# Spreading the attention steps singly between the steps of the first layer

## The edit

The lists of attention steps are cut finer. The two halves of the scores get an entry each, and so do carry, state, and the two halves of the values; the gates and the first part of finish are laid to the new entries of the values. `att` then has 27 entries instead of 21, spread over the same 29 layer steps. No instruction is added or taken away, and the order of the attention steps among themselves changes in that the first gate of the next chunk stands between the halves of the values.

```diff
@@ -75,9 +75,9 @@
     att = [[("gate", 0, 0)], [("gate", 0, 1), ("prepare", 1)], [("pack", 0, 0), ("pack", 0, 1)]]
     for c in range(CPB):
         more, later = c + 1 < CPB, c + 2 < CPB
-        att += [[("scores", c, 0), ("scores", c, 1)], [("carry", c), ("state", c)],
-                [("values", c, 0), ("values", c, 1)] + more * [("gate", c + 1, 0)],
-                more * [("gate", c + 1, 1)] + [("finish", c, 0)],
+        att += [[("scores", c, 0)], [("scores", c, 1)], [("carry", c)], [("state", c)],
+                [("values", c, 0)] + more * [("gate", c + 1, 0)],
+                [("values", c, 1)] + more * [("gate", c + 1, 1)] + [("finish", c, 0)],
                 [("finish", c, 1)] + more * [("pack", c + 1, 0)],
                 [("finish", c, 2)] + more * [("pack", c + 1, 1)] + later * [("prepare", c + 2)]]
```

## The program it belongs to

```python
def _attn_ref(q, k, v, i_gate, f_gate, o_gate):      # B, H, S, D = 4, 8, 768, 40
    ...
    for t in range(S):
        kt, vt, qt = (k[:, :, t], v[:, :, t], q[:, :, t])
        m_new = np.maximum(f_gate[:, :, t] + m, i_gate[:, :, t])
        f_stab = np.exp(f_gate[:, :, t] + m - m_new)
        i_stab = np.exp(i_gate[:, :, t] - m_new)
        m = m_new
        C = f_stab[:, :, None, None] * C + i_stab[:, :, None, None] * np.einsum('bhd,bhe->bhde', vt, kt)
        n = f_stab[:, :, None] * n + i_stab[:, :, None] * kt
        h_tilde = np.einsum('bhde,bhe->bhd', C, qt)
        denom = np.maximum(np.abs(np.einsum('bhd,bhd->bh', n, qt)[:, :, None]), 1.0)
        y[:, :, t] = h_tilde / (1.0 + np.exp(-o_gate[:, :, t])) / denom
...
def _moe_ref(x, w_in, w_out, alpha):                 # 3072 x 320, 2048 hidden
    h = x @ w_in
    g = np.maximum(h, 0.0) + alpha * np.minimum(h, 0.0)
    return (g @ w_out).astype(np.float32)

def _moe2_ref(x, w1, w2, w3, w_out):                 # 3072 x 320, 768 hidden
    h = np.maximum(np.maximum(x @ w1, x @ w2), x @ w3)
    return (h @ w_out).astype(np.float32)

def reference(...):                                  # attention, first layer, second layer
    ...
```

## The kernel as it stood

| | before |
|---|---|
| median of 3 runs | 792.83 us (790.95 to 792.98) |
| the profiled execution | 790.95 us, span 789.0 us |
| TensorE busy | 751.1 us (95%), 4658 matmuls |
| TensorE weight loads busy | 704.1 us (89%) |
| VectorE busy | 530.6 us (67%) |
| ScalarE busy | 299.5 us (38%) |
| GpSimd busy | 179.0 us (23%) |
| chain that ended last | TensorE 87%, VectorE 5%, DMA 3% |
| of that chain: hidden (L598), project (L614 to L616, L618, L619) | 21%; 5%, 5%, 5%, 3%, 3% |
| of that chain: scores (L534), carry (L541), state (L549), values (L568) | 5%, 2%, 2%, 1% |

### Its profile

How to read it: one execution, slowest core, us unless ns; L and a number is a source line. 1 busy time by engine, 2 the same in 40 slices (tenths; PEclk the granted TensorE clock), 3 DMA queues, 4 the chain that set the end, 5 groups by cost and what they waited for, 6 DMA issues and landing times.

```text
span 789.0 us, 13965 instructions
## 1 busy us (share of the span) xinstructions
PE 751.1 (95%) x4658; PEld 704.1 (89%) x4658; DVE 530.6 (67%) x882; ACT 299.5 (38%) x685; POOL 179.0 (23%) x202
## 2 busy tenths in 40 slices
PE   1669999999999999999999999999999999999997
PEld 1659999999999999999999999998888888888886
DVE  7698997997997997997997984944242432334222
ACT  3635426436536436436436435521211212121211
POOL 5492342342432432432432410000000000000000
PEclk9958999999999999999999999999999999999999
DMA  6970321321222222222220007130100202000000
GB/s 200 287 238 21 118 70 48 113 68 64 97 68 69 93 68 79 84 68 80 81 68 25 0 0 243 53 104 2 50 25 0 73 0 73 0 34 1 33 1 33
DMA packets 37144, 55.92 MB, mean 71 GB/s; under 512 B 3329, under 2 KB 27458, under 8 KB 36738
## 3 DMA queue, kind: packets, MB, share of 16 engines
q1 hardware_dynamic: 36690, 54.57, 21.6%
q10 hardware_dynamic: 432, 1.06, 0.5%
HBM read 47.65 MB, written 7.96 MB: 70 GB/s over the span
## 4 chain that ended last, share of the span: by engine, by line
PE 87%; DVE 5%; DMA 3%; issue 1%; SPq 1%; ACT 1%; ACTq 0%; POOL 0%; DVEq 0%
PE bank L641 25%; PE bank L598 21%; PE bank L614 5%; PE bank L616 5%; PE bank L615 5%; PE bank L534 5%; PE bank L654 3%; PE bank L619 3%; PE bank L618 3%; PE bank L655 3%; PE bank L656 3%; DMA wout_raw<-in_w_out 2%; PE bank L541 2%; PE bank L549 2%; PE bank L568 1%
## 5 line engine op out<-in xcount | busy, mean ns | idle before, releaser
L598 PE MATMUL bank<-x_split,w_hi 128*128 128x384 f32 x640 | 180.4, 347 | 0.7 <-ACT x_split L739 0.7
L598 PE MATMUL bank<-x_split,w_lo 128*128 128x384 f32 x384 | 130.6, 340 | 0.0
L598 PEld LDWEIGHTS bank<-x_split,w_hi 128*128 128x128 f32 x640 | 118.8, 190 | 2.9 <-DVE g_full L966 1.8
L774 ACT ACTIVATE g_hi<-g_full 128x384 fp32r<-128x384 f32 x128 | 66.7, 521 | 105.5 <-DVE g_full L966 105.5
L758 ACT ACTIVATE g_full<-bank 128x384 f32<-128x384 f32 x128 | 62.5, 488 | 111.3 <-PE bank L598 103.5
L1003 DVE TENSOR_TENSOR best<-bank,first_of_max 128x512 f32<-128x512 f32 x36 | 24.9, 692 | 108.1 <-PE bank L641 81.3
L614 PE MATMUL bank<-g_hi,wproj 128*128 128x384 f32 x256 | 90.7, 354 | 1.2 <-DVE g_lo L954 1.2
L954 DVE TENSOR_TENSOR g_lo<-g_full,g_hi 128x384 fp32r<-128x384 f32 x128 | 74.5, 582 | 25.3 <-ACT g_hi L774 23.8
L616 PE MATMUL bank<-g_hi,wproj 128*128 128x384 f32 x256 | 86.5, 338 | 0.0
L615 PE MATMUL bank<-g_lo,wproj 128*128 128x384 f32 x256 | 86.5, 338 | 0.0
L966 DVE SCALAR_TENSOR_TENSOR g_full<-g_full,beta,bank 128x384 f32<-128x384 f32 x128 | 77.9, 609 | 10.5 <-ACT g_full L758 9.1
(11 more groups left out here) (115 smaller groups left out, 1485.1 us busy)
## 6 DMA issues: line engine op xcount, KB each, us to landing
u_bcast<-u_scratch SPq DMA_DIRECT2D x24, 512.0 KB, 4.3
kvo<-in_kvo SPq DMA_DIRECT2D x24, 484.0 KB, 3.5
out<-final SPq DMA_DIRECT2D x6, 640.0 KB, 3.6
layer_scratch<-rows SPq DMA_DIRECT2D x8, 384.0 KB, 2.4
q_t<-in_q_t SPq DMA_DIRECT2D x24, 120.0 KB
k_t<-in_k_t SPq DMA_DIRECT2D x48, 60.0 KB
wproj_raw<-in_w_out SPq DMA_DIRECT2D x1, 2560.0 KB, 15.7
w_raw<-in_w_max SPq DMA_DIRECT2D x2, 1152.0 KB, 9.0
```

What stands on the lines that cost most here:

```text
L598: ins = pe.matmul(ps[:, 0:T], w[:, a, f], xs[:, x, :], start=(m == 0), stop=(m == 7))
L774: act.activation(gh[:, j % G_SLOTS, :], gf[:, j % GF_SLOTS, :], ACT.Copy).then_inc(g_hi_done, 1)
```

## Expected

TensorE was taken to bound the loop, so its own stream decides: 792.8 us, plus 5.4 us for 63 more returns to the layer, minus 1.2 us of waits removed, gives 797.0 us, range 793.5 to 800.0 us.

## Measured

Slower: a run takes 0.51% more time than it did.

The changed kernel takes 795.71 us (median of 12 runs, 793.91 to 799.3), the kernel before 792.63 us in the same sessions (12 runs, 790.08 to 794.74). The ratio is 1.0051, with a 95% interval of 1.0034 to 1.0068: slower by 4.0 us, between 2.7 and 5.4 us. (The two medians differ by only 3.1 us. The ratio rests on more executions of the changed kernel, 20 in all, from 793.91 to 799.3 us, whose median is 796.3 us.) The profiled execution took 796.36 us, its span is 794.5 us; that of the kernel before took 790.95 us.

What follows compares the result with a forecast made beforehand.

Steps and rivals of the forecast that it cites:

- TensorE sets the time in the loop: Loop's seven passes: over the middle 200 us TensorE is busy for all 200 us, VectorE for 176.48 us.
- Each return to the layer costs 0.085 us, and 63 more cost 5.4 us: TensorE's stream: three more islands in each of three chunks, seven passes, make 63 returns at about 0.085 us, 5.4 us more.
- What can come back are the waits, 1.2 us: Weight loads of values and hidden step wait about 5 us over the loop; perhaps 1 to 1.5 us of it goes.
- No large new wait, because VectorE has slack: Last chunk: its finish comes one step later, but no large new wait was expected since VectorE has slack.
- waits at the end of the pass: End of each pass: new waits, as the last chunk's output arrives later, could bring 800 us; no separate chance given.

## Afterwards

### Why the prediction was right, and which of its terms were not

**The outcome.** The change made the kernel slower by 0.51% (0.34 to 0.68%), 4.0 us; forecast were 797.0 us and a 72% chance of slower by over 0.3%, measured are 795.71 us. The main cause is in the loop's seven passes, each 59.41 us long instead of 58.83 us. Of the 0.58 us, 0.23 us is a longer stream of matmuls and 0.35 us a new wait of TensorE for VectorE at the end of the pass, which six of the seven passes have: behind the turn of the second chunk's output, project step 14 waits for its input `g_lo`. 7 x 0.23 + 6 x 0.35 = 3.7 us, against 4.0 us by the ratio and 3.1 us by the medians. With VectorE relieved of one 1.14 us reciprocal per pass (the output of those heads is then left undivided) and TensorE's stream as it was, the wait went, a pass took 59.02 us, and the kernel's ratio to the one before fell from 1.0051 to 1.0018.

**"TensorE sets the time in the loop": right.** It was busy for 58.83 of the 58.83 us of a pass in the kernel before. With less work for VectorE in the changed kernel nothing but TensorE's wait went.

**"Each return to the layer costs 0.085 us, and 63 more cost 5.4 us": the step that was wrong, though its number is in the trace.** A return is the step from an island of attention matmuls back to the matmuls of the layer. The prediction read the distance behind the first layer matmul, 0.26 us where 0.175 us is usual, and that did come 63 times more: the hidden and project steps of a pass grew by 0.79 us, 5.5 us in all. It didn't read the distance ahead of it. The last matmul of the scores, of carry and of state is followed by the layer after 0.03 us, where these fp32 matmuls otherwise stand 0.11 us apart, also from one step to the next. So a return from them costs about nothing in all, and 42 of the 63 were of this kind. The scores became shorter by 0.25 us in a pass and carry by 0.25 us, against 0.51 us in the layer. With just these steps put together again a pass without its waits took 59.05 us, against 59.06 us for the changed kernel counted in the same way. Behind the bf16 values nothing comes back. With the halves of the values alone put together again a pass without its waits took 58.77 us, so the 21 returns behind them cost 0.10 us each, 2.0 us in all. That is what the returns cost, instead of 5.4 us.

**"What can come back are the waits, 1.2 us": right in kind, too large.** The prediction looked for them in the waits of the weight loads. Those did not shrink; at the values they rose from 2.9 to 5.4 us between 100 and 450 us, one short wait for each of twice as many islands. What came back is a wait that it had not seen, 0.11 us in each pass between the halves of the last chunk's values, 0.8 us in all.

**"No large new wait, because VectorE has slack": wrong.** The busy share (51.5 of 58.8 us) is an average. VectorE's idle time lies at the start of the pass, and from the last chunk's scores to the turns it had none in the changed kernel: the last chunk's `y` was done at 297.40 us and `g_lo` for project 14 at 297.86 us, 0.36 us after TensorE could have used it. The slack that counts is that of the last stretch before the turns. The chance of waits at the end of the pass was named, with 800 us, but only as a side case.

**Luck.** The returns were put 3.4 us too high, the waits that come back 0.4 us too high, and 2.1 us of new waits were left out. These errors nearly cancel, and that is why the total came out within 1.3 us. Half of the measured slowdown has a cause that the sum put at nothing.

**What makes VectorE late.** Not the last chunk's new place alone: with only the last chunk moved, a pass took 58.81 us and had no wait. Not the other chunks alone either: with only the first two moved, the wait at the turns was gone, but VectorE was 3.3 us behind TensorE at the last chunk's first product instead of 1.7 us, and the values, which stood early there, waited 1.3 us, for 60.53 us a pass. The first two chunks make VectorE late by 1.5 us and the last chunk's place takes the room in which it could catch up. In the trace of the changed kernel a little over half of this lateness is operations of VectorE that take longer, the rest is idle time ahead of the second chunk. Moving the last part of finish one hidden step later did not help; the wait moved from project 14 to project 15 and grew to 0.9 us. The waits hang on the order in a way that no count of islands shows: with the scores, carry and state put together again they grew to 1.3 us in a pass.

**The stretched operations.** In each pass VectorE needed 52.31 instead of 51.51 us for the same instructions. An example from the changed kernel, VectorE and then GpSimd:

```profile
345.41 1.17 DVE L954 TENSOR_TENSOR g_lo<-g_full,g_hi 128x384 fp32r<-128x384 f32 x1
```

```profile
345.13 1.04 POOL L1125 TENSOR_TENSOR prob<-prob_rest 128x512 bf16<-128x512 f32 x1 [1.03 <-DVE prob_rest L891]
346.12 1.05 POOL L1134 TENSOR_TENSOR state_decayed<-state,tables 120x328 f32<-120x328 f32 x1
```

`g_lo` takes 0.55 us when no operation of GpSimd runs long beside it, and ends here 0.41 us after GpSimd's product, as if it had stood still for most of that and run then. GpSimd's next operation takes 1.05 us here, and so it does for every chunk of the changed kernel's loop; in the kernel before it took 0.73 us for every one. The Trainium skill, "SBUF — State Buffer", section "SBUF: two separate sides", says that VectorE and GpSimd have one pair of ports in common under an exclusive lock, that whichever starts first holds it for its whole instruction and the other one fully blocks, and that a VectorE operation with two SBUF inputs is among those concerned when GpSimd's operation reads SBUF. The trace agrees in this row, 1.17 against 0.55 us. Such rows are not new with the change. All 59 VectorE operations of the kernel before that took over 0.15 us more than the shortest of their kind overlapped with one of GpSimd's, and so did all 62 of the changed kernel. What the change moved is which operations meet, and where in the pass.

**Also open.** In the profiled execution of the changed kernel the loop's first hidden step already starts 0.87 us later (60.98 against 60.11 us), in a part where TensorE's order is the same. That is within what single executions of one kernel differ by (790.08 to 794.74 us for the kernel before), and no run looked into it.

### What to carry to other kernels

Cutting the work between an engine's main steps finer has two prices that the busy time doesn't show: a return to the main stream for some of the pieces, and a new backlog of the engine behind. Count both, but read the whole seam before pricing it: the distance ahead of the first matmul of the main stream as well as the one behind it. Better, measure an island from start to start whole and in halves together with its neighbours. Before trusting the slack of a second engine, look at its idle time in the last stretch ahead of a fixed point, here the turns, and not at its share over the pass.

### What the runs showed of the hardware that was not expected

- At the end of an island of fp32 matmuls of 128 columns, and of the fp32 transposes of a turn, the first 384-column matmul starts 0.03 us after the last narrow one, where the narrow ones stand 0.112 us (transposes 0.108 us) apart, and its own successor comes 0.085 us late. The two cancel. Behind the bf16 values, whose last matmul has 41 columns and is followed after 0.03 us anyway, only the 0.085 us remains. A change between two narrow fp32 steps costs nothing (0.110 to 0.112 us, the usual distance), and neither does the change from the 384-column matmuls to a narrow step: 0.17 to 0.18 us, the usual distance.
- The Trainium skill, "TensorE: Matmul & The Clock Gate", section "Back-to-back issue gap", says that the spacing of matmuls in a stream is set by the matmul and its weight load together, and gives about 81 ns for 128 columns. No kind of narrow matmul here stands at that distance, at full clock: the fp32 ones of 128 columns stand 112 ns apart, the transposes 108 ns, and the bf16 ones of 123 columns are followed after 53 ns. No run here takes the weight loads apart from the matmuls, so whether they make the cost of a return is not shown.
